# A pair's attention scores: all tiles 64 rows by 32 columns, down-sampled and local matmuls interleaved

## What was changed

The 64 columns of a down-sampled block are given as two matmuls of 32 columns each, so there are 12 in place of 6, and all scores have tiles of 64 rows and 32 columns. Head h's down-sampled tiles write output partitions 64h to 64h+63. Behind each block of four down-sampled matmuls stand eight local ones whose output partitions are those of the other head's down-sampled tiles: windows 2 and 3 of a group for head 0, windows 0 and 1 for head 1. The other 24 local matmuls stand at the end. `down_scored` is signalled by the last down-sampled matmul, with 16 local ones before it and 32 behind it. The same number of local matmuls with the same operands is made.

```diff
+            def down_score(j, h, c):
+                rows, first = slice(D * h, D * h + D), DSTEP * j + TW * c
+                return pe.matmul(score_d[D * h + TW * c:D * h + TW * (c + 1), j, :], qkd[rows, 0, first:first + TW],
+                                 qkd[rows, 1, :], start=True, stop=True)
+
+            def local_score(g, i, h):
+                rows, t = slice(D * h, D * h + D), TI * g + i
+                return pe.matmul(score_l[TW * i:TW * (i + 1), h, g, :], qk_sb[rows, 0, Q0[t]:Q0[t] + TW],
+                                 qk_sb[rows, 1, K0[t]:K0[t] + TW], start=True, stop=True)
+
             def scores(u):
                 pe.wait_ge(qk_summed, u + 1)
                 ge(pe, x_ready, u)
                 for j in range(DJ):
-                    for h in range(2):
-                        rows = slice(D * h, D * h + D)
-                        mm = pe.matmul(score_d[rows, j, :], qkd[rows, 0, DSTEP * j:DSTEP * j + DROWS], qkd[rows, 1, :],
-                                       start=True, stop=True)
-                mm.then_inc(down_scored, 1)
-                for t in range(TG * TI):
-                    g, i = t // TI, t % TI
-                    for h in range(2):
-                        rows = slice(D * h, D * h + D)
-                        mm = pe.matmul(score_l[TW * i:TW * (i + 1), h, g, :], qk_sb[rows, 0, Q0[t]:Q0[t] + TW],
-                                       qk_sb[rows, 1, K0[t]:K0[t] + TW], start=True, stop=True)
+                    for c in range(2):
+                        for h in range(2):
+                            mm = down_score(j, h, c)
+                    if j == DJ - 1:
+                        mm.then_inc(down_scored, 1)
+                    for g in range(2 * j, 2 * j + 2):
+                        for i in range(2):
+                            for h in range(2):
+                                local_score(g, 2 * (1 - h) + i, h)
+                for g in range(TG):
+                    for i in range(2):
+                        for h in range(2):
+                            mm = local_score(g, 2 * h + i, h)
                 mm.then_inc(local_scored, 1)
```

## The program it belongs to

```python
def _attn_ref(q, k, v):
    B, H, S, D = q.shape                      # 4, 8, 576, 64
    factor = 4; Sd = S // factor; scale = 1.0 / np.sqrt(D)
    q_d = q.reshape(B, H, Sd, factor, D).mean(axis=3)   # k_d, v_d likewise
    out_d = sm_attn(q_d, k_d, v_d)
    out_up = np.repeat(out_d, factor, axis=2)
    mask = np.abs(pos[:, None] - pos[None, :]) < factor
    scores = np.where(mask, scale * np.matmul(q, k.transpose(0, 1, 3, 2)), -1000000000.0)
    ...                                       # softmax, out_local = attn @ v
    return out_up + out_local

x = attention as (2304, 512)
x = ((x @ w1) * (x @ w2)) @ w3 @ w_out              # d_ff 1024
out = np.maximum(np.maximum(x @ u1, x @ u2), x @ u3) @ u_out   # d_ff 768
```

## The kernel as it stood

| | before |
|---|---|
| median of the runs | 689.08 us (686.68 to 689.37) |
| the profiled execution's own time | 687.46 us |
| its span | 685.7 us |
| PE (TensorE matmul) busy | 672.1 us, 98% |
| VectorE, ScalarE, GpSimd busy | 399.6, 269.4, 348.8 us |
| granted TensorE clock | 1.00 in all of the slices |
| TensorE idle before matmuls of L904 and L911, all 16 pairs | 1.9 us and 0.2 us |
| longest total waits of TensorE | L921 for VectorE 2.8 us, L894 for ScalarE 2.2 us |

### Profiler output for the unedited kernel

One profiled execution on the slowest core, in us unless ns is written; L12 is line 12 of the kernel. 1 busy time (PEld: TensorE's weight loads), 2 busy tenths in 40 slices (PEclk: granted clock), 3 DMA queues, 4 the chain that ended last, 5 costly groups with the idle time before them and its releaser, 6 DMA issues.

```text
span 685.7 us, 16896 instructions
## 1 busy us (share of the span) xinstructions
PE 672.1 (98%) x6848; PEld 643.4 (94%) x6848; DVE 399.6 (58%) x755; ACT 269.4 (39%) x590; POOL 348.8 (51%) x368
## 2 busy tenths in 40 slices
PE   8999999999979999999999998999999999999998
PEld 7878989999979999999999998999999999999997
DVE  4464655656566654367444463576576666756673
ACT  5465433434433344466445463122431223312230
POOL 6989667857864244455254443124571335804341
PEclk9999999999999999999999999999999999999999
DMA  9885478989756769967999597997399774997732
GB/s 311 271 281 162 139 225 248 263 261 267 207 164 213 245 191 322 343 223 260 331 353 375 190 369 274 414 356 266 113 385 347 238 248 142 335 372 244 241 113 92
DMA packets 91180, 178.21 MB, mean 260 GB/s; under 512 B 8160, under 2 KB 40160, under 8 KB 90336
## 3 DMA queue, kind: packets, MB, share of 16 engines
q1 hardware_dynamic: 91104, 177.14, 76.2%
HBM read 135.69 MB, written 41.42 MB: 258 GB/s over the span
## 4 chain that ended last, share of the span: by engine, by line
PE 78%; POOL 9%; issue 5%; DVE 3%; DMA 3%; ACT 1%; SPq 1%; POOLq 0%; DVEq 0%; ACTq 0%
PE psum L894 24%; PE psum L896 23%; PE psum L895 23%; DMA weights_stream<-attention 2%; PE psum L933 2%; POOL room L1689 2%; PE psum L911 2%; PE psum L904 1%; PE psum L942 1%; PE psum L921 1%; DMA attention<-ident 1%; POOL h_split L1689 1%; POOL attention L1693 1%; POOL room L1732 1%; POOL room L1734 1%
## 5 line engine op out<-in xcount | busy, mean ns | idle before, releaser
L1689 POOL TENSOR_TENSOR second_split<-xy,second_split 128x384 fp32r<-128x384 f32 x99 | 104.3, 1072 | 157.4 <-ACT second_split L1463 157.4
L894 PE MATMUL psum<-second_split,weights_split 128*128 128x384 f32 x402 | 135.0, 336 | 2.8 <-ACT xy L1463 2.2
L896 PE MATMUL psum<-second_split,weights_split 128*128 128x384 f32 x402 | 134.3, 334 | 0.0
L895 PE MATMUL psum<-second_split,weights_split 128*128 128x384 f32 x402 | 134.3, 334 | 0.0
L894 PE MATMUL psum<-weights_split 128*128 128x384 f32 x278 | 93.7, 337 | 0.2 <-ACT gate L1463 0.2
L896 PE MATMUL psum<-weights_split 128*128 128x384 f32 x278 | 92.9, 334 | 0.0
L895 PE MATMUL psum<-weights_split 128*128 128x384 f32 x278 | 92.9, 334 | 0.0
L1689 POOL TENSOR_TENSOR weights_split<-xy,weights_split 128x384 fp32r<-128x384 f32 (+1 forms) x65 | 74.4, 1162 | 20.7 <-ACT weights_split L1463 20.4
L894 PEld LDWEIGHTS psum<-second_split,weights_split 128*128 128x128 f32 x402 | 75.4, 188 | 4.6 <-ACT xy L1463 2.5
L895 PEld LDWEIGHTS psum<-second_split,weights_split 128*128 128x128 f32 x402 | 75.5, 188 | 0.0
L896 PEld LDWEIGHTS psum<-second_split,weights_split 128*128 128x128 f32 x402 | 75.5, 188 | 0.0
(11 more groups left out here) (143 smaller groups left out, 1400.0 us busy)
## 6 DMA issues: line engine op xcount, KB each, us to landing
weights_split<-weights_stream SPq DMA_DIRECT2D x39, 768.0 KB, 5.3
weights_split<-weights_stream SPq DMA_DIRECT2D x54, 512.0 KB, 5.8
weights_split<-gate_weights_stream SPq DMA_DIRECT2D x105, 256.0 KB, 4.6
weights_stream<-attention SPq DMA_DIRECT2D x48, 256.0 KB, 3.9
xy<-wa SPq DMA_DIRECT2D x40, 256.0 KB, 5.0
attention<-qk SPq DMA_DIRECT2D x16, 576.0 KB, 4.3
weights_stream<-attention SPq DMA_DIRECT2D x24, 384.0 KB, 3.8
weights_split<-weights_stream SPq DMA_DIRECT2D x6, 1152.0 KB, 5.0
```

The source lines that it names most:

```text
L894: pe.matmul(out, lhs[:, 0], rhs[:, 0], start=first, stop=False, skip_group_check=read_between)
L895: pe.matmul(out, lhs[:, 0], rhs[:, 1], start=False, stop=False, skip_group_check=read_between)
L896: return pe.matmul(out, lhs[:, 1], rhs[:, 0], start=False, stop=last, skip_group_check=read_between)
L1689: return pool.tensor_tensor(out, full, high.bitcast(F32), ALU.subtract)
```

## Measured

Slower: a run takes 1.5% more time than it did.

| | before | changed |
|---|---|---|
| median of the runs | 689.23 us (686.68 to 690.14) | 698.92 us (695.89 to 702.96) |
| ratio, 95% interval | | 1.015 (1.009 to 1.021) |
| the profiled execution's span | 685.7 us | 701.2 us |
| a pair's scores, undisturbed | 1.83 us | 1.54 us |
| TensorE idle until "issue", groups of 0.2 us and more | 1.9 us | 12.0 us |

A forecast was written before the change was run, and what follows sets the result against it. The prediction took TensorE, busy 98% of the span, to bound the kernel; 0.3 us saved a pair times 16 is 4.8 us, less waits about 4.3 us, giving 684.8 us, range 680.0 to 690.5.

The forecast's parts named there:

- a pair's scores get about 0.3 us shorter: In each pair's scores: 1.3 to 1.65 us in place of 1.84, taken as 0.3 us saved, 4.8 us over 16 pairs.
- two column tiles over the same rows stream side by side: In the scores: 12 down-sampled matmuls keep about 0.7 us on four tiles while 24 local ones run on the other four.
- The prediction's way to a slower kernel: In the scores: column tiles don't stream together, or full queues block local matmuls; pair 2.1 us, kernel 693 us; slower had 0.14.
- what the scores lose or gain mostly reaches the end: Between full 128x128 products on TensorE: a pair's saving mostly shortens the kernel, about 4.3 us of 4.8 us.
- 0.5 of the 4.8 us off for waits: Over 16 pairs: some of the 4.8 us saved goes into waits, leaving about 4.3 us.

## Review

### Why the prediction was wrong

**The main cause.** TensorE ran out of instructions. They come in packets of 256, and in the attention part the changed kernel lost 10.5 us to stops that ended about 1.4 us behind the landing of such a packet, where the kernel before lost 2.3 us. The clock was granted at half for 17.0 us, which cost another 7.4 us; 5.8 of these followed three of the stops, 1.6 a wait for ScalarE. Together with 3.9 us of longer waits in the dense part, 3.1 of them for stores of the output, this outweighs the 4.6 us that the scores gave, and makes the 15.5 us between the profiled executions. The medians differ by 9.7 us: the profiled execution of the changed kernel is the slowest of four, and the others were not traced.

**That a pair's scores get about 0.3 us shorter: right.** Undisturbed they take 1.54 us and took 1.83. With the 12 down-sampled matmuls all ahead of the local ones they took 1.72 us: 0.11 us is the change of tile shape that is no longer there, 0.18 us the interleaving.

**That two column tiles over the same rows stream side by side: right.** Nine down-sampled records are in flight on four tiles, where five or six were on two, and the 12 matmuls in a row take no longer than the 6 did. The prediction's way to a slower kernel was that they don't, so that each pair takes 2.1 us and the kernel 693 us. That named the wrong reason: a pair takes that long or longer only where it stops.

**That what the scores lose or gain mostly reaches the end: this step failed.** The prediction read "TensorE is busy 98%" as the engine's work being the only limit, and took 0.5 of the 4.8 us off for waits. The supply of instructions was no term of its sum. Measured, 4.6 us were gained and 20 us of stops, half clock and waits added in the profiled execution. A pair's scores had 216 matmul and weight-load instructions in 1.83 us; the change makes them 240 in 1.54 us, shortly behind the 208 of another pair's matmuls with the values. Before, 256 instructions in a row never started in less than 3.96 us; in the changed kernel they did in 2.70 us. In these two kernels a packet itself takes 0.9 to 1.8 us, and TensorE goes on 1.2 to 1.6 us behind its landing.

**Density alone does not make a stop; the packet must also begin late.** The 256 instructions that started in 2.70 us, at 75.0 us, had no stop among them. The 256 ahead of the changed kernel's six stops of 0.6 us and more took 3.3 to 6.5 us. In the traces a packet begins at the earliest some 155 instructions past a multiple of 256, and the stops stand 294 instructions behind that place. The packets of the six stops began 2.7 to 9.1 us later than they could have by this count, five of them more than 4 us. In the attention part of the changed kernel 13 of 34 packets were over 4 us late, in the kernel before 5 of 33. Why they were late, and whether the change made them so, is not shown.

**What shows that it is the instructions.** The eight traces have 27 such stops of 0.6 us or more, and all of them stand at the same place in TensorE's stream, number 193 behind a multiple of 256. The 12 matmuls in a row, with nothing interleaved, gave 7.3 us of stops and 700 us. Interleaved but with 6 matmuls as before there were 0.3 us of stops, and that kernel was slower (695 us) by its blocks of 2.38 us. The changed kernel with 6 local matmuls a pair left out, so that it has as many instructions as before at the same places, had 3.4 us, no half clock, and was faster than before by 0.4% (0.1 to 0.8), most of which the missing matmuls explain. When all instructions were shifted by half a block, the stops moved to other pairs.

**Count and place both matter.** The kernel before, shifted by half a block and otherwise untouched, took 696.3 us against 686.8, and the changed one shifted took 694.2. At that place no loss by the change is seen. So a good part of the 1.5% may be that the 24 further instructions a pair moved the rest away from boundaries that happened to suit it; how much, against the denser scores, is not settled, since the profiled execution of the shifted kernel before took 693.0 us, 3 us less than its median, and its stops cost only 1.7 us more. Padding by a whole block, which leaves the places as they were, also gave 694.9 us against 688.3, 4.9 us of it by a later start of the first scores. Also open is why output stores landed later in the dense part, where no instruction packet is near: 3.1 us in the changed kernel, 2.8 us in the shifted one before, half a microsecond in the two interleaved kernels with the count of before.

The Trainium skill, "Runtime: NRT & Kernel Launch", Instruction fetch mechanics, has the blocks of 16 KiB, 256 instructions, and calls the cost of crossing one "mostly hidden". The trace agrees on the blocks (54 and 56 packets of 16,384 bytes) and, for the kernel before, on the cost (2.3 us over all of them). It differs in the changed kernel, with six stops of 0.7 to 2.3 us.

### What to carry to other kernels

Many small matmuls in a row have a second limit beside the array: they can outrun the fetching of their own instructions. In these traces the 256 instructions ahead of a stop took 3.3 to 9.1 us, so there is no safe density to read off; what counts as well is how late the packet begins. Before splitting matmuls to use more tiles, count the instructions as well as the columns, and look in the trace for idle time put down to "issue" that ends a little over a microsecond behind a packet of the instruction queue. Then number the engine's instructions: if the stops stand at one and the same number behind multiples of 256, it is their supply. And when a kernel with a long stream of instructions moves by a per cent, shift it by half a block without other change before the edit gets the credit or the blame.

### What the runs showed of the hardware that was not expected

- A shift of TensorE's instructions by 128, with no other change, moved the time by 1.3% (0.7 to 1.9).
- All 27 stops of 0.6 us and more stand at number 193 behind a multiple of 256 in the recorded stream, whatever instruction is there: small matmuls, weight loads and full-sized products.
- TensorE goes on 1.2 to 1.6 us after the packet with its next instructions has landed, in all seven kernels that had such stops.
- Idle times of 2.0 to 3.1 us were followed by half the clock for 3.4 or 6.8 us in some cases (2.20, 2.04, 2.25 and 3.05 us in the changed kernel) and not in others (2.03 and 2.21 us in the kernel before, 2.03 us in the changed one).
- 64x64 and 64x32 tiles do not overlap: four more changes between them cost 0.55 us a pair.
